# Three score products of a chunked recurrence as column tiles of one chunk each

### Which function is being tuned?

```python
for t in range(S):                      # S = 768, D = 40
    y[:, :, t] = np.einsum('bhd,bhde->bhe', rt, state)
    Sa = np.einsum('bhde,bhe->bhd', state, at)
    state_decay = state * wt[:, :, None, :] - np.einsum('bhd,bhe->bhde', Sa, bt)
    state = state_decay + np.einsum('bhd,bhe->bhde', vt, kt)
```

### What does the change do?

The three products L, RV and RU are each made as four products, one per chunk, with 32 columns of weights and 32 columns per head of the moving operand, and they write 32 partitions each. PSUM then holds, for each head, 32 columns in place of 128. VectorE's mask reads these 32 columns four times over (a broadcast) and writes the same 128 x 128 matrix per head as before. Advances 1, 2 and 3 move to later places in TensorE's order: behind RV, behind the solve, and behind the reads. VectorE's order stays.

```diff
             def scores(a, which):
...
-                mm(cols(o, P, nh, P), l, r, start=True, stop=True).then_inc(full, 1)
+                for c in range(CPB):
+                    q = slice(c * C, (c + 1) * C)
+                    m = mm(cols(o[q, :], C, nh, C), l[:, q], r[:, :, q], start=True, stop=True)
+                m.then_inc(full, 1)
...
             def reads(y):
...
-                mm(cols(o, P, nh, P), nut[0:R, y % 2, :], rmask[0:R, y % PR, 0:nh, :], start=True, stop=True)\
-                    .then_inc(full, 1)
+                for c in range(CPB):
+                    q = slice(c * C, (c + 1) * C)
+                    m = mm(cols(o[q, :], C, nh, C), nut[0:R, y % 2, q], rmask[0:R, y % PR, 0:nh, q], start=True, stop=True)
+                m.then_inc(full, 1)
...
-                if live(s):
-                    advance(s, 1)
                 if live(a):
                     scores(a, "RV")
                 if live(s):
-                    advance(s, 2)
+                    advance(s, 1)
                 if live(m_):
                     solve(m_)
                 if live(s):
-                    advance(s, 3)
+                    advance(s, 2)
                 if live(y):
                     reads(y)
+                if live(s):
+                    advance(s, 3)
                 if live(s):
                     turn_states(s)
                     corrections(s)
...
             def masked(dst, step, nh):
-                o = got(step)[:, 0:nh * P].rearrange("p (j t) -> p j t", t=P)
-                v.tensor_tensor(dst, o, cmask[:, :].unsqueeze(1).to_broadcast([P, nh, P]), ALU.mult).then_inc(free_v, 1)
+                o = got(step)[:, 0:nh * C].rearrange("p (j t) -> p j t", t=C)
+                to = [P, nh, CPB, C]
+                m = cmask[:, :].rearrange("p (c t) -> p c t", t=C)
+                v.tensor_tensor(dst.rearrange("p j (c t) -> p j c t", t=C), o.unsqueeze(2).to_broadcast(to),
+                                m.unsqueeze(1).to_broadcast(to), ALU.mult).then_inc(free_v, 1)
```

### What does the profiler show before the change?

How to read it: one execution, slowest core, us unless ns; L and a number is a source line. 1 busy time by engine, 2 the same in 40 slices (tenths; PEclk the granted TensorE clock), 3 DMA queues, 4 the chain that set the end, 5 groups by cost and what they waited for, 6 DMA issues and landing times.

```text
span 1413.3 us, 29483 instructions
## 1 busy us (share of the span) xinstructions
PE 1267.7 (90%) x11192; PEld 1048.2 (74%) x11192; DVE 683.8 (48%) x1877; ACT 488.8 (35%) x1457; POOL 336.9 (24%) x570
## 2 busy tenths in 40 slices
PE   2279999999999999999877788899988999889999
PEld 0157777777777777777666678788888888878898
DVE  6675665555655434444355534453344523545211
ACT  4243333433333322222244433343334423334211
POOL 4246727538448316310027000000000000000000
PEclk9999999999999889999678998999999999999999
DMA  7453272271362241210214100001000010000000
GB/s 141 124 127 82 79 145 75 80 155 50 98 135 52 73 90 33 70 51 23 85 57 123 34 1 1 10 10 43 1 1 11 10 44 1 10 1 11 10 10 19
DMA packets 128207, 76.92 MB, mean 54 GB/s; under 512 B 93902, under 2 KB 121542, under 8 KB 128070
## 3 DMA queue, kind: packets, MB, share of 16 engines
q1 hardware_dynamic: 128070, 75.03, 21.6%
HBM read 60.84 MB, written 14.16 MB: 53 GB/s over the span
## 4 chain that ended last, share of the span: by engine, by line
PE 38%; DVE 6%; ACT 4%; issue 2%; DMA 0%; SPq 0%; ACTq 0%; DVEq 0%
PE bank L1010 20%; PE ybank L1010 9%; ACT qks L1292 2%; PE bank L1155 2%; DVE qks L1412 2%; PE bank L1140 2%; PE sbank L1129 1%; DVE mx L1447 1%; PE sbank L1130 1%; ACT probs L1305 1%; PE ybank L1231 1%; DVE h L1466 1%; DVE on L1460 1%; ACT h L1312 1%; PE bank L1168 0%
## 5 line engine op out<-in xcount | busy, mean ns | idle before, releaser
L1010 PE MATMUL bank<-us,wc 128*128 128x256 f32 x1152 | 162.3, 297 | 1.3 <-DVE h L1466 1.3
L1010 PEld LDWEIGHTS bank<-us,wc 128*128 128x128 f32 x1152 | 153.0, 202 | 3.6 <-DVE h L1466 2.0
L1010 PE MATMUL ybank<-wc,h 128*128 128x320 f32 x864 | 150.1, 322 | 0.0
L1466 DVE SCALAR_TENSOR_TENSOR h<-bank,h 128x512 fp32r<-128x512 f32 x72 | 49.8, 692 | 188.8 <-ACT h L1312 188.8
L1010 PEld LDWEIGHTS ybank<-wc,h 128*128 128x128 f32 x864 | 133.8, 196 | 0.2
L1305 ACT ACTIVATE probs<-sbank,nm 128x128 f32<-128x128 f32 (+5 forms) x84 | 53.4, 635 | 163.8 <-DVE nm L1448 163.8
L715 DVE SCALAR_TENSOR_TENSOR stt<-cbank,total,bd 120x120 f32<-120x120 f32 (+1 forms) x216 | 70.0, 324 | 69.8 <-PE cbank L501 66.4
L501 PEld LDWEIGHTS cbank<-stt,phi 120*120 120x120 f32 (+1 forms) x408 | 56.6, 176 | 54.7 <-DVE stt L715 45.7
L347 POOL TENSOR_TENSOR amask<-pack,hm 120x384 f32<-120x384 f32 (+1 forms) x72 | 54.6, 760 | 177.5 <-PE rot L446 177.5
L501 PE MATMUL cbank<-stt,phi 120*120 120x120 f32 (+1 forms) x408 | 87.9, 298 | 3.3 <-DVE stt L715 2.6
L384 POOL TENSOR_TENSOR invs<-invs,outer 128x31 f32<-128x31 f32 (+15 forms) x155 | 86.4, 557 | 12.2
(11 more groups left out here) (152 smaller groups left out, 2813.0 us busy)
## 6 DMA issues: line engine op xcount, KB each, us to landing
pack<-in_em SPq DMA_DIRECT2D x12, 720.0 KB, 6.6
rmask<-in_rz SPq DMA_DIRECT2D x48, 180.0 KB, 2.9
pack<-in_em SPq DMA_DIRECT2D x48, 120.0 KB, 2.8
vtok<-in_vn SPq DMA_DIRECT2D x6, 640.0 KB, 7.1
probs<-x_scratch SPq DMA_DIRECT2D x4, 960.0 KB, 5.2
out<-yst SPq DMA_DIRECT2D x24, 160.0 KB, 1.9
invs<-in_ident SPq DMA_DIRECT2D x6, 512.0 KB, 7.2
inv_scratch<-invs SPq DMA_DIRECT2D x6, 512.0 KB, 3.5
```

What stands on the lines that cost most here:

```text
L1010: m = nc.tensor.matmul(o, l, rr, start=first and n == 0, stop=last and n == len(pairs) - 1)
L1466: v.scalar_tensor_tensor(h2[:, i % 3, 1, :, :], o, 0.0, f(h2[:, i % 3, 0, :, :]), ALU.max, ALU.subtract)\
```

### What were the times without the change?

| | before |
|---|---|
| median of 3 runs | 1419.51 us (1416.18 to 1419.63) |
| profiled execution's own time, span | 1415.18 us, 1413.3 us |
| PE busy in the span | 1267.7 us (90%) |
| DVE, ACT, POOL busy in the span | 683.8, 488.8, 336.9 us |
| PE busy in 300 to 400 us (inside the recurrence) | 99.59 of 100 us |
| DVE busy in 300 to 400 us | 59.59 of 100 us |
| mean granted clock in 300 to 400 us, 400 to 500 us | 1.00, 0.92 |

### Faster or slower?

Run time went up by 19.4%.

The kernel became slower: 1695.8 us, median of 4 runs (1692.13 to 1698.97), against 1419.57 us of before (1416.18 to 1423.03); the ratio is 1.1945 with a 95% interval of 1.1907 to 1.1983. The profiled execution took 1694.76 us with a span of 1692.9 us, 279.6 us more than before.

The account below looks back on a forecast made before the run. It took TensorE, almost without a gap in the recurrence, as the bound. Net savings of about 0.3 us in 44 ticks and 0.8 us in 25 gave 13 + 20 = 33 us off 1419.5: 1387 us, range 1362 to 1409.

Parts of the forecast that it names:

- what the change takes out of its queue counts, until a wait takes its place: In the recurrence TensorE runs almost without a gap; cutting three products saves about 1.1 us per three-head tick, 0.8 us per two-head.
- The price that the prediction put on a tile product: On TensorE, four column tiles of 96 columns take 0.30 us, against 0.75 us for wide L and 0.66 us for the read.
- VectorE's mask with its broadcast costs the same: VectorE still writes as many masked elements, so its mask is left at 0.53 us.
- The way to slower that the prediction named: Broadcast runs VectorE at twice the time; three masks add 1.6 us, some 0.4 us a tick net, 1450 us; slower chance 0.07.
- the one of the outputs for the read's mask: Outputs take the bank that the read's mask frees; with the carry about 0.6 us later, they wait some 0.5 us more.
- a gap of 0.25 us in front of the last advance: Advance 3, now last before the state transposes, must wait for VectorE's step of advance 2; estimated gap 0.25 us.
- The sum of some 0.3 to 0.8 us off a tick: Net saving: about 0.3 us in 44 ticks while VectorE prepares a later unit, about 0.8 us in the 25 behind.

### Why was the prediction wrong?

The prediction was 1387 us, faster by 33 us; measured were 1695.8 us against 1419.57 us.

The main cause: with all three score products cut to a quarter of their columns, TensorE ran at its lower clock level, 1.2 GHz, through the whole recurrence. The granted clock was 0.50 in every 100 us from 100 to 900 us, where in the recurrence of before (100 to 700 us) it had been 0.91 to 1.00. A tick of the pipeline with three heads went from 9.22 to 14.08 us, an output instruction that no edit touched went from 288 to 414 ns on average, and the recurrence ended 279.6 us later, which is the whole growth of the span. With the wide form kept and only the columns cut, the kernel took 1701.13 us; with the four column tiles kept and all columns streamed, it took 1439.73 us. With all columns in the middle third of the units alone, the instruction took 414, 288 and 414 ns in the three thirds. The clock also fell with all columns streamed, for a tick or a few, and came back; with few columns in all three products it stayed down. That VectorE's spread mask, which always went with few columns in all three, has no part in it is argued from its unchanged length, not shown.

The step that failed is the first: "what the change takes out of its queue counts, until a wait takes its place". It priced every instruction that stays at the length that it had at full clock. The busy time of the three products did fall, but the rest of TensorE's work became longer (that output instruction's busy time rose from 56.9 to 96.4 us). TensorE was busy in 99.9 of 100 us after as it was in 99.6 before, so the busy share gave no sign. A sign was there in the trace of before: from about 483 to 507 us, behind ticks of two-head units with their narrower products and one wait of 0.26 us for VectorE, the clock went down to 0.50, with TensorE busy from there on:

```profile
480.00:490.00 10.00, 9.84 (x84) 7.21 (x85) 2.95 (x9) 2.92 (x11) 0.83 (x1) 0.66 0.49 102
490.00:500.00 10.00, 10.00 (x76) 8.40 (x74) 2.62 (x7) 2.44 (x9) 0.00 (x0) 0.50 0.11 27
```

The table of before had this as a clock of 0.92 in 400 to 500 us, and the prediction had no term for the clock. The sign was a weak one: the same two-head ticks one block earlier (361 to 392 us) ran at 1.00. It told that the clock can fall in this recurrence, not that it would stay down.

The Trainium skill, "TensorE: Matmul & The Clock Gate", section "What's actually happening", says that the throttled state is the default and that activity releases it. The trace agrees in so far as the clock stood at 0.50 after a cut of TensorE's work and came back where that work was put back, though TensorE was busy in 99.6 to 100.0 of every 100 us at 0.50.

The price that the prediction put on a tile product, 0.30 us for 96 columns by four chunks against 0.66 us, was right: with the read product alone in tiles and the clock up, it took 0.31 us. So the cut itself was rightly sized at full clock.

That VectorE's mask with its broadcast costs the same was right: 513, 502 and 492 ns on average for the three, against 513, 513 and 499 ns. The way to slower that the prediction named, a mask at twice the time, did not come about; the slowdown had another cause.

Of the two waits that were to be given back, the one of the outputs for the read's mask was right in mechanism and near in size: the prediction said some 0.5 us a tick, and with the order alone changed and the products wide the weight loads of the outputs waited 9.2 us in 20 waits in 300 to 500 us. (The prediction put a scan at 0.55 us on the way to that mask; in the tick from which it read the rest, the scan took 0.71 us.) The other, a gap of 0.25 us in front of the last advance, was not seen in that run: in 300 to 500 us TensorE's products stood still for the outputs alone. What the prediction missed in the order is again the clock. With the order alone changed the kernel took 1452.77 us, ratio 1.031 (1.0243 to 1.0377), and I estimate from the starts of its ticks that most of the loss lies in stretches in which the clock was down. With all three products in tiles, and so at the low clock, the new order seems to help: with the old one the kernel took 1721.54 us in its one run, the change 1695.8 us.

The sum of some 0.3 to 0.8 us off a tick was thus never paid out as a whole, since the three cuts together were never seen at full clock. A part was: with the read product alone in tiles and the clock up, most steady three-head ticks went from 9.22 to 9.02 us, 0.20 us of the 0.35 us by which the product became shorter, and the kernel took 1400.98 us against 1418.2 us, one run each.

What stays open: how far the columns can be cut before the clock stays down here (one product of three left it up, three did not; two were not tried), and what starts its falls, with the order alone as in the kernel before.

### What carries over to other kernels?

Where TensorE is the bottleneck, read the granted clock by short windows before you take work out of its queue, also where its busy share is near 100%. A dip in a kernel that is mostly at full clock, as behind some of the two-head ticks here, says that the clock can fall there; it does not say whether it will come back after the cut. Price a cut at both clock levels, and try it on one product before all: here one product in tiles left the clock up, while three cost 276 us. Check the clock by an instruction that no edit touches; its length told the level where the record did not.

### What did the runs show of the hardware?

The record of the granted clock can read 1.00 through a stretch that runs at the lower level. With the tiles in the old order, and with wide products of few columns, it said 1.00 from 200 to 800 us, while the 128x40 instruction took 414 ns as in the change's profile at 0.50, and the kernels took 1721.54 and 1701.13 us. Three of the four timed runs of the change, too, have a mean clock of 0.98 in the record at spans of 1690 to 1697 us. The Trainium skill, "TensorE: Matmul & The Clock Gate", section "Seeing it yourself", warns that the clock's trace events have been seen to be unreliable; these runs agree.

The clock stayed at 0.50 for some 800 us with TensorE busy in 99.6 to 100.0 of every 100 us up to 900 us, so a busy TensorE in the profile is no proof of full speed. A clock that is down can come back without a rise in the busy share, too: with all columns in the middle third, the 128x40 instruction went from 414 to 288 ns while TensorE was busy in 19.56 of 20.00 us (400 to 420 us) after 20.00 of 20.00 us (320 to 340 us).
